# Ten peeling steps of VectorE move behind the attention, and the work around the first expert blocks is reordered

**Profiler page.** One profiled execution on the slowest core, in us unless ns is written; L12 is line 12 of the kernel. 1 busy time (PEld: TensorE's weight loads), 2 busy tenths in 40 slices (PEclk: granted clock), 3 DMA queues, 4 the chain that ended last, 5 costly groups with the idle time before them and its releaser, 6 DMA issues.

```text
span 604.4 us, 9680 instructions
## 1 busy us (share of the span) xinstructions
PE 579.2 (96%) x3060; PEld 493.0 (82%) x3061; DVE 304.5 (50%) x719; ACT 245.3 (41%) x546; POOL 95.6 (16%) x142
## 2 busy tenths in 40 slices
PE   5899999899799999999999999999999999999995
PEld 4699899798678888888888888888888888888883
DVE  7666568977656236422364433454333544333431
ACT  4666676432255235212333433343333434333331
POOL 5531500981111111111000000001000002000002
PEclk9999999799999999999999999999999999999998
DMA  9795347411645411261052333235333225333201
GB/s 251 170 263 147 91 121 254 163 58 8 230 155 192 172 53 35 104 208 43 28 161 86 102 105 104 73 93 166 105 105 102 86 74 173 106 104 101 73 1 70
DMA packets 100175, 71.54 MB, mean 118 GB/s; under 512 B 36144, under 2 KB 85296, under 8 KB 100144
## 3 DMA queue, kind: packets, MB, share of 16 engines
q1 hardware_dynamic: 96880, 60.59, 33.9%
q0 software_dynamic: 3264, 10.56, 4.9%
HBM read 61.31 MB, written 9.82 MB: 118 GB/s over the span
## 4 chain that ended last, share of the span: by engine, by line
PE 83%; DVE 7%; SPq 4%; issue 2%; ACT 2%; POOL 0%; DMA 0%; POOLq 0%; DVEq 0%; ACTq 0%
PE bank L1294 11%; PE bank L1296 11%; PE bank L1295 11%; PE bank L1307 5%; PE bank L1305 5%; PE bank L1306 5%; PE bank L1189 4%; PE bank L1210 4%; PE bank L1212 3%; PE bank L1191 3%; PE bank L1211 3%; PE bank L1190 3%; PE bank L1001 3%; PE bank L1009 2%; SPq L417 1%
## 5 line engine op out<-in xcount | busy, mean ns | idle before, releaser
L1742 DVE TENSOR_TENSOR hid<-bank,sig 128x512 f32<-128x512 f32 x36 | 24.9, 691 | 138.0 <-PE bank L1296 138.0
L762 ACT ACTIVATE probs<-probs,neg_max 128x184 f32<-128x184 f32 x96 | 42.2, 440 | 38.8 <-DVE neg_max L1417 38.5
L723 POOL DMA_INDIRECT out_dram<-o_sb,out_idx x12 | 11.7, 977 | 286.9 <-ACT o_sb L729 284.2
L1294 PE MATMUL bank<-x_hi,w_hi_g 128*128 128x512 f32 x144 | 56.5, 392 | 0.0
L1296 PE MATMUL bank<-x_hi,w_lo_g 128*128 128x512 f32 x144 | 56.1, 389 | 0.0
L1307 PE MATMUL bank<-w_hi_o,hid_lo 128*128 128x512 f32 x144 | 56.0, 389 | 0.0
L1295 PE MATMUL bank<-x_lo,w_hi_g 128*128 128x512 f32 x144 | 56.0, 389 | 0.0
L1294 PE MATMUL bank<-x_hi,w_hi_v 128*128 128x512 f32 x144 | 56.0, 389 | 0.0
L1295 PE MATMUL bank<-x_lo,w_hi_v 128*128 128x512 f32 x144 | 56.0, 389 | 0.0
L1296 PE MATMUL bank<-x_hi,w_lo_v 128*128 128x512 f32 x144 | 56.0, 389 | 0.0
L1305 PE MATMUL bank<-w_hi_o,hid_hi 128*128 128x512 f32 x144 | 56.0, 389 | 0.0
(11 more groups left out here) (259 smaller groups left out, 1223.3 us busy)
## 6 DMA issues: line engine op xcount, KB each, us to landing
stage_g<-in_moe_w_gate_dram SPq DMA_DIRECT2D x36, 256.0 KB, 3.1
stage_v<-in_moe_w_val_dram SPq DMA_DIRECT2D x36, 256.0 KB, 3.6
stage_o<-in_moe_w_out_dram SPq DMA_DIRECT2D x36, 256.0 KB, 2.6
w_raw<-in_moe_w_dram SPq DMA_DIRECT2D x4, 1024.0 KB, 6.3
w_raw<-in_moe_w_dram SPq DMA_DIRECT2D x2, 2048.0 KB, 11.4
y_tokens<-y_cur POOLq DMA_DIRECT2D x13, 256.0 KB, 2.3
q_in<-in_q_dram SPq DMA_DIRECT2D x12, 256.0 KB, 2.9
k_raw<-in_k_dram SPq DMA_DIRECT2D x16, 192.0 KB, 3.7
```

What stands on the lines that cost most here:

```text
L1294: pe.matmul(bank[w][:, :], w_hi[u][w][:, cols], x2_hi[:, tg, kk, :], start=(kk == 0), stop=False)
```

**Starting point.**

| What | Value |
|---|---|
| measured time, median of 3 | 606.6 us (606.46 to 607.37) |
| the profiled execution's own time | 606.03 us |
| its span | 604.4 us |
| TensorE busy | 579.2 us (96%) |
| VectorE busy | 304.5 us (50%) |
| ScalarE busy | 245.3 us (41%) |
| GpSimd busy | 95.6 us (16%) |

**Computes.**

```python
# attention: B, H, S, D = 2, 8, 768, 64
scores_l = scale * q @ k.T           # masked to |i - j| < 16
scores_s = scale * q @ k_sum.T + log(32)   # k_sum: max over blocks of 32 keys
a = softmax(concat([scores_l, scores_s]))
x = a @ concat([v, v_sum])           # v_sum: mean over blocks
# experts: N, D, E, F = 1536, 512, 8, 1024
logits = x @ w_gate
e_idx = argmax(logits, axis=1)
gate_w = softmax(logits)[arange(N), e_idx]
eom = sigmoid(x @ w_output_gate)
for e in range(E):
    mask = e_idx == e
    out[mask] = gate_w[mask, None] * eom[mask, e, None] * (relu(x[mask] @ w1[e]) @ w2[e])
# gated MLP: 1536 x 512, hidden 1536
y = (sigmoid(out @ w_gate2) * (out @ w_val)) @ w_out
```

**Change tried.** In the attention, the steps of `peel` that nothing in the attention needs are gathered into `peel_rest()`, which runs behind `x_star_copy(1)`, before the last logits. Behind the attention, the factor comes before `split_x(1)`; the lanes and block values come before the table; the token indices come before the rest of the table; `split_h(1)` is cut in halves around the table; `x_cur_copy(2)` and `split_x(2)` come before `y_copy(0)`. TensorE makes block 0's product in bank 7 and the tokens in bank 6, the tokens after four chunks of `down(0)`. GpSimd no longer waits for the table before the first gather of rows, and ScalarE not before `split_h(1)`.

```diff
 # GpSimd
             pool.sem_inc(y_free, 1)
+            for i in range(2):
+                pool.wait_ge(x_stored[i], 16 * (NT // 2))
             pool.wait_ge(f_stored, 32)
...
-            for i in range(2):
-                pool.wait_ge(x_stored[i], 16 * (NT // 2))
+            gather(2)
             pool.wait_ge(table_ready, 1)
             blocks = pool.value_load(table[0:1, T_NB:T_NB + 1], min_val=NT, max_val=NBLK)
-            gather(2)
             gather(3)
 # ScalarE
             relu(1)
+            act.wait_ge(h_turned, 2)
+            for half in range(2):
+                if half:
+
+                    act.wait_ge(y_made, 1)
+                copy(h_hi[:, 4 * half:4 * half + 4, :], bank[3 + half][:, :].rearrange("p (k c) -> p k c", c=P)).then_inc(h_hi_ready, 1)
+            split_gv(0, 32)
             act.wait_ge(table_ready, 1)
...
-            split_h(1)
-            split_gv(0, 32)
             split_x(2)
 # TensorE
             turn_h(0)
             up(1, 0)
-            down(0, 0)
+            down(0, 0, range(0, 4), 7)
             tokens()
+            down(0, 0, range(4, 6), 7)
             turn_h(1)
+            down(0, 0, range(6, KF), 7)
             down(1, 0, range(0, KF // 2))
 # VectorE, in the attention: ten instructions of peel at (TB+3, 1), (TB+3, 4), (TB+4, 1), (TB+4, 2)
-                if (n, c) == (TB + 3, 1):
-                    step(dve.tensor_scalar(star_in[:, :], star_pos[:, :], PEEL * P - FAR_RANK, None, ALU.is_lt),
-                         dve.tensor_tensor(picked[:, own, :], out_l[:, own, :], onehot[:, own, :], ALU.mult),
-                         dve.memset(slot_part[:, TB:NT, E:C], 0.0))
...
+            def peel_rest():
+
+                own = slice(0, TB)
+                step(dve.tensor_scalar(star_in[:, :], star_pos[:, :], PEEL * P - FAR_RANK, None, ALU.is_lt),
+                     dve.tensor_tensor(picked[:, own, :], out_l[:, own, :], onehot[:, own, :], ALU.mult),
+                     dve.memset(slot_part[:, TB:NT, E:C], 0.0),
+                     dve.scalar_tensor_tensor(out=order_key[:, :], in0=star[:, :], scalar=-100.0, in1=iota_me8[:, :],
+                                              op0=ALU.mult, op1=ALU.add),
+                     dve.tensor_scalar(pad9[:, E:C], count_max[:, :], -1.0, float(PEEL * P), ALU.mult, ALU.add))
+                step(dve.scalar_tensor_tensor(out=slot_part[:, own, E:C].rearrange("p t o -> p (t o)"), in0=star_pos[:, :],
+                                              scalar=FAR_RANK, in1=star_in[:, :], op0=ALU.add, op1=ALU.mult),
+                     dve.tensor_scalar(star_mine[:, :], star_in[:, :], -1.0, 1.0, ALU.mult, ALU.add),
+                     dve.tensor_scalar(pad9[:, E:C], pad9[:, E:C], 0.0, None, ALU.max),
+                     dve.tensor_tensor(upto[:, :, :], bc(order_key[:, :], E), bc_mid(order_key[:, :], E), ALU.is_ge))
+                step(dve.tensor_tensor(onehot[:, own, :], onehot[:, own, :], bc(star_mine[:, :], E), ALU.mult),
+                     dve.memset(used9[:, E:C], 0.0),
+                     dve.memset(cum_blk9[:, E:C], float(PEEL)))
...
             tile(NT - 1, 1, 8 * (NT - 2), last=2)
             x_star_copy(1)
+            peel_rest()
 # VectorE, behind the attention
-            split_x(1)
             dve.wait_ge(f_zeroed, 16)
...
             dve.reciprocal(factor[:, :, :], bc(fsum[:, 3, :], XW - DM)).then_inc(factor_ready, 1)
+            split_x(1)
             dve.wait_ge(rank_done, 1)
...
             dve.wait_ge(token_done, 1)
...
             dve.tensor_copy(gather_cur[:, :], gather_idx[:, PEEL:PEEL + 1]).then_inc(gather_set, 1)
+
+            step(dve.tensor_tensor(le_used[:, :, :], le_blk[:, :, :], bc_mid(used9[0:1, :], NSLOT), ALU.mult),
...
+            split_h(1, (0,))
...
+            dve.tensor_copy(table[:, 0:T_NB + 1], table_f[:, 0:T_NB + 1]).then_inc(table_ready, 1)
+            split_h(1, (1,))
...
+            x_cur_copy(2)
+            split_x(2)
             dve.wait_ge(f_gathered, 16 * PEEL)
             step(dve.tensor_copy(fac[:, 0:PEEL], f_star[:, :, 0]))
-            y_copy(0)
-            split_h(1)
+            y_copy(0, 7)
```

More of the change, by code:

```diff
@@ L1200, in turn_h, with down @@
                 last.then_inc(h_turned, 1)
-            def down(i, kth, chunks=range(KF)):
+            def down(i, kth, chunks=range(KF), b=5):
                 for kk in chunks:
@@ L1209, in down @@
                     lo = w2_lo[:, bass.ds(kth % 2, 1), kk, :]
-                    pe.matmul(bank[5][:, :], h_hi[:, kk, :], hi, start=(kk == 0), stop=False)
-                    pe.matmul(bank[5][:, :], h_hi[:, kk, :], lo, start=False, stop=False)
-                    last = pe.matmul(bank[5][:, :], h_lo[:, kk, :], hi, start=False, stop=(kk == KF - 1))
+                    pe.matmul(bank[b][:, :], h_hi[:, kk, :], hi, start=(kk == 0), stop=False)
+                    pe.matmul(bank[b][:, :], h_hi[:, kk, :], lo, start=False, stop=False)
+                    last = pe.matmul(bank[b][:, :], h_lo[:, kk, :], hi, start=False, stop=(kk == KF - 1))
                     if kk == KF - 1:
@@ L1225, in tokens @@
                 for t in range(NT):
-                    last = pe.matmul(bank[7][:, 0:2 * NSLOT], lane_hot[:, t, :], block_val[:, t, :, :].rearrange("p a b -> p (a b)"),
+                    last = pe.matmul(bank[6][:, P:P + 2 * NSLOT], lane_hot[:, t, :], block_val[:, t, :, :].rearrange("p a b -> p (a b)"),
                                      start=(t == 0), stop=(t == NT - 1))
@@ L1497, in peel @@
                                              in1=bc_mid(iota_p[:, :], TB), op0=ALU.add, op1=ALU.is_equal).then_inc(star_hots, 1)
-                if (n, c) == (TB + 3, 1):
-                    step(dve.tensor_scalar(star_in[:, :], star_pos[:, :], PEEL * P - FAR_RANK, None, ALU.is_lt),
-                         dve.tensor_tensor(picked[:, own, :], out_l[:, own, :], onehot[:, own, :], ALU.mult),
-                         dve.memset(slot_part[:, TB:NT, E:C], 0.0))
-                    step(dve.scalar_tensor_tensor(out=slot_part[:, own, E:C].rearrange("p t o -> p (t o)"), in0=star_pos[:, :],
-                                                  scalar=FAR_RANK, in1=star_in[:, :], op0=ALU.add, op1=ALU.mult),
-                         dve.tensor_scalar(star_mine[:, :], star_in[:, :], -1.0, 1.0, ALU.mult, ALU.add))
                 if (n, c) == (TB + 3, 3):
@@ L1569, in _, with split_h @@
             x_star_copy(1)
-            def split_h(i):
-                for half in range(2):
+            peel_rest()
+            def split_h(i, halves=(0, 1)):
+                for half in halves:
                     rows = slice(4 * half, 4 * half + 4)
@@ L1576, in split_h, with y_copy @@
                                       h_hi[:, rows, :].bitcast(F32), ALU.subtract).then_inc(h_lo_ready[half], 1)
-            def y_copy(i):
+            def y_copy(i, b=5):
                 dve.wait_ge(y_made, i + 1)
                 dve.wait_ge(y_free, i + 1)
-                dve.tensor_scalar(y_cur[:, :], bank[5][:, :], fac[:, bass.ds(i, 1)], None, ALU.mult).then_inc(y_ready, 1)
+                dve.tensor_scalar(y_cur[:, :], bank[b][:, :], fac[:, bass.ds(i, 1)], None, ALU.mult).then_inc(y_ready, 1)
             dve.wait_ge(logit_ready, NT)
@@ L1613, in _ @@
             split_h(0)
-            step(dve.tensor_tensor(base[:, :], cum_blk, nblk[:, :], ALU.subtract),
-                 dve.tensor_reduce(cum_used[:, :], r_ee[1][:, :, :], AX.X, ALU.add))
+            step(dve.tensor_tensor(base[:, :], cum_blk, nblk[:, :], ALU.subtract))
             step(dve.scalar_tensor_tensor(out=r_rank[:, :, :], in0=bc_mid(base[:, :], NT), scalar=float(P),
                                           in1=bank[6][:, 0:NT * E].rearrange("p (t e) -> p t e", e=E),
-                                          op0=ALU.mult, op1=ALU.add),
-                 dve.tensor_tensor(le_blk[:, :, :], bc_mid(cum_blk9[0:1, :], NSLOT), bc(iota_p[0:1, 0:NSLOT], C), ALU.is_le))
+                                          op0=ALU.mult, op1=ALU.add))
@@ L1620, in _ @@
             step(dve.tensor_tensor(r_cand, r_rank[:, :, :], onehot[:, :, :], ALU.mult),
[L1621 to L1625, removed]
+                 dve.tensor_reduce(cum_used[:, :], r_ee[1][:, :, :], AX.X, ALU.add))
@@ L1626, in _ @@
+            step(dve.tensor_reduce(slot[:, :], slot_part[:, :, :], AX.X, ALU.add))
+            step(dve.tensor_copy(slot_i[:, 0, :], slot[:, :]))
             step(dve.tensor_scalar(slot_i[:, 1, :], slot_i[:, 0, :], 7, None, ALU.logical_shift_right),
                  dve.tensor_scalar(slot_i[:, 2, :], slot_i[:, 0, :], P - 1, None, ALU.bitwise_and))
-            step(dve.tensor_copy(slot_f[:, :, :], slot_i[:, 1:3, :]),
-                 dve.tensor_reduce(table_f[:, T_K:T_K + 1], cum_used[0:1, :], AX.X, ALU.max))
@@ L1631, in _ @@
[L1631 to L1638, removed]
@@ L1639, in _ @@
-            step(dve.tensor_scalar(table_f[:, T_EXP:T_EXP + E], table_f[:, T_EXP:T_EXP + E], float(E - 1), None, ALU.min))
```

(42 more changed lines are left out.)

**Outcome.** Run time stayed within half a per cent, up by 0.2%.

The changed kernel takes 607.7 us (median of 19 runs, 606.01 to 611.93) against 606.62 us before (19 runs, 605.73 to 608.61). The ratio is 1.002 with a 95% interval of 1.0011 to 1.003: 0.1 to 0.3% slower. 603.6 us was forecast. The profiled execution took 608.81 us, one of the longer ones; its span is 2.8 us longer than before. The moved steps are twelve instructions and not ten, three of them memsets.

What follows compares the result with a forecast made beforehand. TensorE, 96% busy, was taken to bound the kernel, so only its gaps and slow clock could be won. 1.7 + 1.5 us, with 0 to 0.7 us from block 1's start, gave about 3 us less: 603.6 us, range 601.3 to 606.4.

Steps and rivals of the forecast that it cites:

- The gain in the attention would be lost again: Attention: moved steps put TensorE 3 to 5 us earlier there, nearly all lost waiting for the last tokens' one-hots.
- The one-hots would come 1.6 us after GpSimd's last split: Behind the attention: GpSimd's remaining splits end at 134.9 us, the last tokens' one-hots come at about 136.5 us.
- Block 1 would start within 0.7 us of its old time: Block 1's start: between 0.7 us earlier and 0.7 us later than before, judged from rank matmuls at 137.17 us.
- No slow clock was counted behind this wait: Block 1, behind the one-hots: half clock losing 2.8 us appears only in the slower case ending at 608.3 us.
- The reordering would close the gaps for block 1's h_lo and block 2's x_cur: Blocks 1 and 2: the h_lo wait is covered, 1.7 us, and most of the 1.8 us x_cur wait goes, 1.5 us.
- That gain would last through the rest: Behind block 2: weight loads start from the same, earlier gather, so the gain should last through the MLP.
- the strongest rival: Block 1: late one-hots and xe_lo, half clock 2.8 us, lateness 1 to 2 us, one gap kept: 608.3 us; slower 0.06.

**Why the prediction was wrong.**

- **The main cause.** The kernel is slower because the moved peeling steps of VectorE, now just ahead of the last tokens' one-hots, meet GpSimd's last weight splits there. A step on 128x6 elements stood 2.17 us until GpSimd's split ended, TensorE waited 2.7 us for the one-hots, and its clock then fell (0.57 from 140 to 145 us). With the steps put back into the attention alone the kernel took 605.5 us, with the steps moved alone 610.2 us, against 606.4 us before. So the reordering alone gains 1.0 us, and the moved steps take 2.2 us or more. With the steps left where the change puts them and only GpSimd's last split delayed it took 604.6 us. The Trainium skill, "SBUF — State Buffer", section "SBUF: two separate sides", says that VectorE and GpSimd share one pair of ports as an exclusive lock, which an operation of either holds to its end, for VectorE in its two-port modes or with two SBUF inputs (these only against an operation of GpSimd that reads SBUF). The trace agrees: 2.17 us with the split beside it and 0.17 us without.
- **The gain in the attention would be lost again: right.** 3 to 5 us were forecast for the attention. Counted from the end of GpSimd's first split of the star's weights, TensorE was 3.5 us earlier behind it (16.6 us against 20.05 us), and then waited instead.
- **The one-hots would come 1.6 us after GpSimd's last split: right.** The matmuls that rank the tokens began 1.84 us after its end (137.87 us against 136.03 us). Both stood 1.1 to 1.4 us later in the span than forecast (134.9 and 136.5 us), because the star's weights had landed 1.3 us later in that execution.
- **Block 1 would start within 0.7 us of its old time: wrong, and this step failed.** The forecast reasoned from the start of the rank matmuls, which was indeed only 0.7 us later than before (137.87 against 137.17 us), and took what follows them as unchanged. But block 1's first product began at 141.5 us instead of 139.0 us, 2.5 us later: it came 3.65 us after the rank's start, before the change 1.84 us. Of these 1.8 us some 1.4 us go through ScalarE, where block 0's relu, which makes h_sb, stands behind the exponentials of the gate, and these wait for the one-hots too (TensorE waited 0.7 us for h_sb, before not at all). The other 0.4 us are transposes at the low clock. Where the steps were moved alone the one-hots came at 136.3 us, as forecast, and the rank 0.8 us earlier than before; block 1's product was still 1.0 us late, again 3.65 us after the rank. Without the late weights of this execution, counted from GpSimd's first split, the start was 1.2 us late.
- **No slow clock was counted behind this wait: wrong.** The forecast took one up only in its other case. The idle time moved from the attention to the one-hots, and the slow stretch with it. The first products of block 1 were spaced about 0.43 us instead of 0.23 us, and the first six took 2.71 us instead of 1.51 us: all of the 1.2 us lost in block 1's product.
- **The reordering would close the gaps for block 1's h_lo and block 2's x_cur: right, and rightly sized.** 3.2 us were summed. From the start of block 0's second product (h by w2) to the transposes of block 2's rows the time fell from 13.36 to 9.89 us, 3.5 us, in the changed kernel and in the one with the steps put back.
- **That gain would last through the rest: wrong, the second step that failed.** 1.8 us of it went at block 3, where TensorE waited 1.6 us for x_cur and 0.6 us for xe_lo, and 0.4 us behind it. The forecast looked at when the gather is issued and not at what VectorE does before its copy. The change puts the padding steps and the loads of table values there. With the padding steps moved out, block 3 came as quickly as before the change (8.65 us after block 2, against 8.69 us before and 10.44 us in the changed kernel), but 1.1 us were given back at block 4, whose gather came late, and the median was only 0.7 us lower (607.0 us).
- **The sum.** +1.2 us for block 1's late start, +1.2 us for the slow clock, -3.5 us for the two closed gaps, +1.8 us at block 3 and +0.4 us behind it make +1.1 us, and the medians differ by 1.1 us. The forecast had -3.2 us for the gaps, up to 0.7 us either way for block 1's start, and nothing for the other three.
- **The side that came true** was the one called the strongest rival: late one-hots, half clock, and a loss. Its 608.3 us was near the measured 607.7 us, in part by luck: it kept one of the two gaps, where both closed and block 3 took 1.8 us instead, and it counted 2.8 us for the clock in block 1, where 1.2 us were lost, and 0.4 us ahead of it. Slower by over 0.2% got a chance of 0.06 and within 0.2% a chance of 0.13, and the outcome lies at the line between them (ratio 1.0011 to 1.003). Both were too little, as the parts were all in the trace before: a stall that moves with the steps, GpSimd's end, and a slow clock behind idle time.

**What to carry to other kernels.**

Before moving a short VectorE step, look at why it is long: if it ends together with an operation of GpSimd, it carries the stall along, and what matters is what GpSimd does at the new place and who waits there. Moving the other party can be the better change. When a wait is met by another wait, do not compare only the starts of the matmul that waited: look at what the engines behind it, here ScalarE, could do in the meantime before and cannot now. Before comparing two single executions, find the event that sets their pace (here the landing of the star's weights) and count from it. A wait closed in one block is only won if the copies and gathers of the next blocks are early enough too, so follow each engine's own queue one or two blocks further than the gap.

**What the runs showed of the hardware.**

- The stall goes with the pair of operations and not with the kind of work. The same 128x6 step took 2.25 us in the attention, 2.17 us behind it and 0.17 us with GpSimd still; a 128x8 step that had taken 0.16 us took 2.36 us when the split was put beside it.
- TensorE began the star's block 0, near the end of the attention, 20.05 and 20.09 us after the end of GpSimd's first star split in the two kernels with the steps in the attention, and 16.60 to 16.62 us after it in the four with the steps moved, although that end lay anywhere from 106.32 to 109.26 us.
- The clock fell where TensorE had been idle, wherever that was: 0.50 from 112 to 118 us before the change, after 2.49 us of work in the 5 us ahead; 0.57 from 140 to 145 us after it, after 1.62 us in 5 us. It stayed at 1.00 where TensorE had 7.61 us of work in the 9 us from 130 us on, with GpSimd's last split delayed. Idle time did not lower it everywhere: in the kernel before, TensorE had 4.06 us of work in the 6 us from 153 us on, behind a wait of 1.7 us and with one of 1.8 us in them, and the clock stayed at 1.00.
- Two loads of table values by VectorE, with nothing else between them, showed as 1.59 us of "issue" ahead of the next step in three kernels, and as 0.81 us in the one whose padding steps were moved ahead of block 2's split_x. Why they differ stays open.
- The wider spread of the changed kernel (606.0 to 611.9 us against 605.7 to 608.6 us) stays open. The landing of the star's weights is a likely part of the spread of every kernel here: in the two profiled executions where GpSimd's first split ended earliest (106.32 and 107.49 us) the time was 2.5 and 1.5 us under the kernel's median, in the two where it ended latest (109.26 and 109.04 us) 0.8 and 1.1 us over it. No run tests this, and none tells why the landing varies. The last 0.4 us of the profiled span are not explained either.
